# Half of a residual to GpSimd, one W copy to GpSimd, the last gate and projection in column halves, and the calls in a new order

### Which function is being tuned?

```python
# B=4 batches, S=1088 positions, 4 heads x 32 = 128 channels
q_p, k_p = phi(q), phi(k)                      # 64 features of 8 x 8 products
x = (q_p @ (k_p^T v)) / (q_p . sum(k_p) + 1e-6)  # linear attention
u = x + real(fft(fft(x, over S), over 128))
ch = relu(((u - mean) / sqrt(var + 1e-6)) @ w_ch1) @ w_ch2     # 128 -> 512 -> 128
x2 = u + ch
h = relu(x2 @ w_in)                             # 128 -> 1024, split in u, v of 512
v_s = w_spatial @ normalise(v) + b_spatial      # 1088 x 1088, per batch
out = (u * v_s) @ w_out                         # 512 -> 128
```

### What was edited?

1. `residual_next(1)`: the second half of batch 1's residual (positions 544 to 1087) is added by GpSimd, the first half stays on VectorE.
2. `w_tail_copy`: the copy of W's last 64 rows into `w_tb` is made by GpSimd instead of ScalarE; `round_w(8)` keeps only the other copy and stands later in ScalarE's list.
3. The last gate and the last projection are made in two column halves (176 each). The projection multiplies by `wo_last`, the unrounded last 128 rows of `w_out`, loaded once more into the place of the DFT table, instead of by `wo_hi` and `wo_lo`.
4. The calls of all five lists are re-ordered in many places; the two stretches shown are those around item 1.

```diff
+        wo_last = sb("wo_last", [P, DM], over="ds_sb")
+        last_cols = ((0, CHUNKS[NC - 1][1] // 2), (CHUNKS[NC - 1][1] // 2, CHUNKS[NC - 1][1]))
...
+            def load_wo_last():
+
+                sp.wait_ge(dft_cos, 2 * B)
+                sp.wait_ge(dft_sin, 2 * B)
+                sp.dma_start(wo_last[:], w_out[(K2 - 1) * P:K2 * P, :]).then_inc(ld_last, 16)
...
+            def w_tail_copy():
+
+                pool.wait_ge(ld_w[(NT - 1) % 2], 16 * ((NT - 1) // 2 + 2))
+                pool.tensor_copy(w_tb[0:TAIL, :], stage[(NT - 1) % 2][0:TAIL, :]).then_inc(w_copied, 1)
+
+            def residual_next(half):
+
+                pool.wait_ge(sums_done, 4)
+                sums = early(1).sums
+                for x, dst, t, _ in spans_of(1, half):
+                    n = dst.shape[1]
+                    pool.tensor_tensor(dst, dst, sums[:, x, 0, t:t + n], ALU.add).then_inc(half_added, 1)
+                pool.wait_ge(half_added, 2)
+                for x, dst, t, op in spans_of(1, half):
+                    n = dst.shape[1]
+                    last = pool.tensor_tensor(dst, dst, sums[:, x, 1, t:t + n], op)
+                last.then_inc(u_done, 1)
...
                 else:
-                    act.wait_ge(setup, 9)
-                    act.activation(w_tb[0:TAIL, :], stage[n % 2][0:TAIL, :], ACT.Copy)
                     act.activation(w_ta[:], stage[n % 2][:], ACT.Copy).then_inc(w_rounded, 1)
...
+            def gate_half(half):
+
+                i = B * NC * K2 - 1
+                a, z = last_cols[half]
+                dve.wait_ge(u_relu, i + 1)
+                dve.wait_ge(s_done, i + 1)
+                dve.wait_ge(g_used, i - 1)
+                nc.vector.tensor_tensor(gT[:, i % 2, a:z], s_bank(NC - 1, K2 - 1)[:, a:z], u_sb[:, i % 2, a:z],
+                                        ALU.mult).then_inc(gate_done, 1)
...
-                if j == B * NC * K2 - 1:
-                    pe.wait_ge(gate_done, j + 1)
-                    for w in wo_sb:
-                        last = mm(out, w[:, d, :].bitcast(F32), gT[:, j % 2, 0:tn], False, w is wo_sb[1])
...
+            def project_end(half):
+
+                j = B * NC * K2 - 1
+                a, z = last_cols[half]
+                if half == 0:
+                    pe.wait_ge(ld_last, 16)
+                pe.wait_ge(gate_done, j + 1 + half)
+                mm(XP[1][:, a:z], wo_last[:], gT[:, j % 2, a:z], False, half == 1).then_inc(g_used, 1)
```

VectorE's list around the residual of batch 1:

```diff
             cos_sin(1, 0)
+            v_norm(0, 0)
+            cos_sin(1, 1)
             h1_rest(0, 2, 0)
             h1_rest(0, 2, 1)
-            v_norm(0, 0)
-            cos_sin(1, 1)
+            v_stats(0, 1)
+            h1_rest(0, 2, 2)
             residual(1, 0)
-            residual(1, 1)
-            h1_rest(0, 2, 2)
             h1_rest(0, 2, 3)
-            v_stats(0, 1)
```

More of the change, by code:

```diff
@@ L217, in fronts, with spans_of @@
             return min(b + 2, B)
+        def spans_of(b, half):
+            u = stream(b)
+            return (((0, u[:, 0:QS], 0, ALU.add), (1, u[:, HS - 1:QS - 1:-1], 1, ALU.subtract)),
+                    ((0, u[:, HS:HS + QS - 1], 0, ALU.subtract), (1, u[:, S - 1:S - QS:-1], 1, ALU.add)))[half]
         @block.sync
@@ L1065, in _ @@
             dft_copy(3, 2)
-            gate_u(1, 2, 0)
             sines_copy(3, 0)
+            out_copy(1, 1)
+            gate_u(1, 2, 1)
+            x2_round(2, 2)
             sines_copy(3, 1)
-            gate_u(1, 2, 1)
+            u_round(3, 0)
             gate_u(1, 2, 2)
-            out_copy(1, 1)
             g_round(1, 2, 0)
+            u_round(3, 1)
             gate_u(1, 2, 3)
-            u_round(3, 0)
-            u_round(3, 1)
-            u_round(3, 2)
             v_relu_of(2, 0)
+            g_round(1, 2, 1)
             square(3, 0)
             v_std_of(2, 0)
-            v_round_of(2, 0)
+            u_round(3, 2)
             v_relu_of(2, 1)
             v_relu_of(2, 2)
-            g_round(1, 2, 1)
+            v_round_of(2, 0)
             square(3, 1)
             v_std_of(2, 1)
+            deviation(3, 0)
             v_relu_of(2, 3)
-            deviation(3, 0)
+            v_round_of(2, 1)
             v_std_of(2, 2)
@@ L1316, in residual @@
                 dve.wait_ge(sums_done, 2 * b + 2)
-                u, sums = stream(b), early(b).sums
-                spans = (((0, u[:, 0:QS], 0, ALU.add), (1, u[:, HS - 1:QS - 1:-1], 1, ALU.subtract)),
-                         ((0, u[:, HS:HS + QS - 1], 0, ALU.subtract), (1, u[:, S - 1:S - QS:-1], 1, ALU.add)))[half]
-                for x, dst, t, _ in spans:
+                sums = early(b).sums
+                for x, dst, t, _ in spans_of(b, half):
                     n = dst.shape[1]
@@ L1323, in residual @@
                 link(last)
-                for x, dst, t, op in spans:
+                for x, dst, t, op in spans_of(b, half):
                     n = dst.shape[1]
@@ L1492, in _ @@
             h1_rest(1, 1, 1)
[L1493 to L1499 removed]
+            v_norm(0, 6)
+            v_stats(0, 7)
+            v_norm(0, 7)
+            h1_rest(1, 1, 2)
+            v_stats(0, 8)
+            h1_rest(1, 1, 3)
+            b_rest()
             add_mlp(1, 1)
@@ L1516, in _ @@
             features_q(2, 0, 1)
+            weights_nd(2)
             gate(0, 1, 0)
-            weights_nd(2)
             ab_rest(2, 1)
+            features_q(2, 1, 0)
+            gate(0, 1, 1)
             den_invert(2, 0)
-            features_q(2, 1, 0)
             features_q(2, 1, 1)
-            gate(0, 1, 1)
             ab_rest(2, 2)
+            gate(0, 1, 2)
             divide(2, 0)
-            gate(0, 1, 2)
             features_q(2, 2, 0)
+            den_invert(2, 1)
             features_q(2, 2, 1)
-            den_invert(2, 1)
             divide(2, 1)
@@ L1583, in _ @@
             gate(1, 0, 3)
+            features_k(3, 0)
             ab_rest(3, 0)
+            features_k(3, 1)
             features_q(3, 0, 0)
-            features_k(3, 0)
-            features_k(3, 1)
             features_q(3, 0, 1)
             weights_nd(3)
+            gate(1, 1, 0)
             ab_rest(3, 1)
-            gate(1, 1, 0)
             gate(1, 1, 1)
@@ L1692, in _ @@
             gate(3, 2, 2)
-            gate(3, 2, 3)
+            gate_half(0)
+            gate_half(1)
         @block.tensor
@@ L2073, in _ @@
             dft_over_d(1, 2)
-            up(0, 2, 1)
+            down(0, 1, 2)
             down(0, 1, 3)
@@ L2079, in _ @@
             dft_over_s(1, 1, 0)
+            up(0, 2, 0)
+            up(0, 2, 1)
             up(0, 2, 2)
+            down(0, 2, 0)
+            down(0, 2, 1)
+            v_half(0, 2)
             up(0, 2, 3)
-            down(0, 2, 0)
-            v_half(0, 2)
-            down(0, 2, 1)
+            v_half(0, 3)
             down(0, 2, 2)
+            down(0, 2, 3)
             center_u(1, 0)
-            down(0, 2, 3)
-            v_half(0, 3)
+            spatial(0, 0, 2, 0, 1)
+            spatial(0, 0, 0, 0, 1)
             center_u(1, 1)
-            spatial(0, 0, 0, 0, 1)
+            spatial(0, 0, 3, 0, 1)
             spatial(0, 0, 1, 0, 1)
-            spatial(0, 0, 2, 0, 1)
-            spatial(0, 0, 3, 0, 1)
-            center_u(1, 2)
             variance(1, 0)
             v_half(0, 4)
+            spatial(0, 0, 2, 1, 2)
+            spatial(0, 0, 1, 1, 2)
+            spatial(0, 0, 3, 1, 2)
+            center_u(1, 2)
             spatial(0, 0, 0, 1, 2)
-            spatial(0, 0, 1, 1, 2)
             variance(1, 1)
-            spatial(0, 0, 3, 1, 2)
-            spatial(0, 0, 2, 1, 2)
+            v_half(0, 5)
             up(1, 0, 0)
+            spatial(0, 0, 1, 2, 3)
             up(1, 0, 1)
+            spatial(0, 0, 2, 2, 3)
+            v_half(0, 6)
             variance(1, 2)
-            v_half(0, 5)
+            spatial(0, 0, 0, 2, 3)
             up(1, 0, 2)
-            spatial(0, 0, 2, 2, 3)
-            spatial(0, 0, 1, 2, 3)
+            up(1, 0, 3)
             down(1, 0, 0)
-            v_half(0, 6)
-            up(1, 0, 3)
             down(1, 0, 1)
-            spatial(0, 0, 0, 2, 4)
+            spatial(0, 0, 0, 3, 4)
+            spatial(0, 0, 3, 2, 3)
             v_half(0, 7)
@@ L2137, in _ @@
             down(1, 1, 3)
+            spatial(0, 0, 0, 6, 7)
             up(1, 2, 1)
             spatial(0, 0, 3, 5, 6)
-            spatial(0, 0, 1, 6, 8)
+            spatial(0, 0, 2, 6, 7)
+            up(1, 2, 2)
             down(1, 2, 0)
-            up(1, 2, 2)
+            down(1, 2, 1)
             up(1, 2, 3)
-            down(1, 2, 1)
-            spatial(0, 0, 2, 6, 7)
+            spatial(0, 0, 3, 6, 7)
+            spatial(0, 0, 1, 7, 8)
+            spatial(0, 0, 3, 7, 8)
             down(1, 2, 2)
-            spatial(0, 0, 3, 6, 7)
@@ L2235, in _ @@
             v_half(1, 0)
             v_half(1, 1)
-            spatial(0, 2, 3, 0, 1)
-            spatial(0, 2, 2, 4, 5)
             center_u(2, 1)
```

(272 more changed lines are left out.)

898 lines of the change are left out of this document (431 added, 467 removed).

### What did one profiled run look like?

How to read it: one execution, slowest core, us unless ns; L and a number is a source line. 1 busy time by engine, 2 the same in 40 slices (tenths; PEclk the granted TensorE clock), 3 DMA queues, 4 the chain that set the end, 5 groups by cost and what they waited for, 6 DMA issues and landing times.

```text
span 447.6 us, 6698 instructions
## 1 busy us (share of the span) xinstructions
PE 435.1 (97%) x2519; PEld 409.4 (91%) x2519; DVE 220.0 (49%) x483; ACT 208.2 (47%) x457; POOL 157.2 (35%) x160
## 2 busy tenths in 40 slices
PE   8899897999999999999999999999999999999997
PEld 7578786999999999999999999999999999999996
DVE  2667788896353525766433545385531036601000
ACT  3675987774334525653442442665432144522111
POOL 3035953852420204732320120862324125532210
PEclk9999999899999999999999999999999999999999
DMA  7943331000310000000120000000000000000000
GB/s 257 267 158 103 100 100 51 1 2 2 117 41 18 1 0 18 1 18 0 62 95 19 0 2 4 14 16 2 1 0 20 0 18 0 18 0 2 17 18 16
DMA packets 7771, 17.65 MB, mean 39 GB/s; under 512 B 735, under 2 KB 3935, under 8 KB 7649
## 3 DMA queue, kind: packets, MB, share of 16 engines
q1 hardware_dynamic: 7740, 17.23, 12.1%
HBM read 15.00 MB, written 2.23 MB: 38 GB/s over the span
## 4 chain that ended last, share of the span: by engine, by line
PE 88%; DVE 3%; ACT 3%; POOL 3%; DMA 2%; issue 1%; DVEq 0%; ACTq 0%; POOLq 0%
PE spatial L1699 51%; PE hidden L1699 20%; PE front L1699 17%; POOL w_lo L371 2%; DMA stage<-wT 2%; ACT w_hi L579 1%; POOL u_lo L380 0%; DVE early L1226 0%; DVE turned L1224 0%; DVE stream L1326 0%; DVE stream L1322 0%; DVE vn L1387 0%; DVE early L1236 0%; POOL w_lo L365 0%; ACT u_hi L683 0%
## 5 line engine op out<-in xcount | busy, mean ns | idle before, releaser
L1699 PE MATMUL spatial<-w_hi,v_hi 128*128 128x352 f32 (+1 forms) x384 | 128.8, 335 | 0.0
L1699 PE MATMUL spatial<-w_lo,v_hi 128*128 128x352 f32 (+1 forms) x384 | 125.8, 328 | 0.0
L1699 PE MATMUL spatial<-w_hi,v_lo 128*128 128x352 f32 (+1 forms) x384 | 125.8, 327 | 0.0
L401 POOL TENSOR_TENSOR g_lo<-late,g_hi 128x352 fp32r<-128x352 f32 (+1 forms) x47 | 45.9, 980 | 175.8 <-ACT g_hi L752 175.8
L1400 DVE TENSOR_TENSOR late<-spatial,late 128x352 f32<-128x352 f32 (+1 forms) x48 | 25.5, 533 | 102.7 <-PE spatial L1699 64.0
L1699 PEld LDWEIGHTS spatial<-w_hi,v_hi 128*128 128x128 f32 x384 | 72.3, 188 | 2.3 <-DVE late L1400 0.3
L1699 PEld LDWEIGHTS spatial<-w_lo,v_hi 128*128 128x128 f32 x384 | 72.3, 188 | 1.7
L1699 PEld LDWEIGHTS spatial<-w_hi,v_lo 128*128 128x128 f32 x384 | 72.1, 188 | 0.0
L422 POOL TENSOR_TENSOR v_lo<-vn,v_hi 128x512 fp32r<-128x512 f32 x32 | 42.8, 1342 | 48.5 <-ACT v_hi L740 48.5
L752 ACT ACTIVATE g_hi<-late 128x352 fp32r<-128x352 f32 (+1 forms) x47 | 23.5, 502 | 44.8 <-DVE late L1400 44.8
L761 ACT ACTIVATE late<-hidden 128x352 f32<-128x352 f32 (+1 forms) x40 | 18.6, 464 | 40.9 <-PE hidden L1699 25.8
(11 more groups left out here) (222 smaller groups left out, 868.4 us busy)
## 6 DMA issues: line engine op xcount, KB each, us to landing
stage<-wT SPq DMA_DIRECT2D x8, 544.0 KB, 3.7
v_sb<-vN SPq DMA_DIRECT2D x4, 576.0 KB, 5.8
stream<-qT SPq DMA_DIRECT2D x3, 544.0 KB, 6.1
out<-o_sb SPq DMA_DIRECT2D x8, 176.0 KB, 1.8
ds_sb<-dft_s SPq DMA_DIRECT2D x1, 1164.5 KB
early<-kT SPq DMA_DIRECT2D x2, 576.0 KB, 3.8
out<-o_sb SPq DMA_DIRECT2D x4, 192.0 KB, 1.9
early_next<-kT SPq DMA_DIRECT2D x1, 576.0 KB, 7.5
```

What stands on the lines that cost most here:

```text
L401: pool.tensor_tensor(g_part[1][:, i % 2, 0:tn], gT[:, i % 2, 0:tn], g_part[0][:, i % 2, 0:tn].bitcast(F32), ALU.subtract).then_inc(g_split, 1)
L1699: return nc.tensor.matmul(out, lhsT, rhs, start=start, stop=stop)
```

### What were the times without the change?

| what | value |
|---|---|
| time, median of three runs | 448.3 us |
| profiled execution | 449.4 us, its span 447.6 us |
| TensorE (PE) busy | 435.1 us, 97% |
| VectorE (DVE) busy | 220.0 us, 49% |
| ScalarE (ACT) busy | 208.2 us, 47% |
| GpSimd (POOL) busy | 157.2 us, 35% |
| chain that ended last | PE 88%, DVE 3%, ACT 3%, POOL 3%, DMA 2% |

### Faster or slower?

The kernel needs nearly the same time, 0.3% less.

The kernel takes 447.82 us after the change, median of 20 runs (446.51 to 450.26). The kernel before, timed beside it in 20 runs, took 449.76 us, 1.5 us more than the three runs of the start had shown. The ratio is 0.997, 95% interval 0.9957 to 0.9983: the change makes the kernel faster by 0.3%, where 0.85% was forecast (444.5 from 448.3 us). That is 1.4 us by the ratio and 1.9 us by the medians, where 3.8 us was forecast.

The account below looks back on a forecast made before the run. The prediction took TensorE to bound the kernel: 448.3 us, less 2.5 (idle time and clock loss), 0.9 (the end) and 0.4 (other re-orderings), gives 444.5 us, range 441.3 to 448.2.

Parts of the forecast that it names:

- TensorE bounds, and time can be had only in the front and behind the last gate.: Whole kernel: TensorE hardly stops from 84 us to the last gate, so only the front and the end can give time.
- About 1.2 us of the 2.35 us idle time goes.: Front, around batch 1's residual: TensorE waits 1.89 us for h_lo and 0.46 us for u_lo; about 1.2 us goes.
- three groups of matmuls: Front, TensorE's hole at batch 1's residual: down(0,2,2), down(0,2,3) and a v_half should fill it.
- the two halves of the residual at their own rates: Batch 1's residual: GpSimd's four pieces estimated at 2.9 us, against 3.2 us for VectorE's eight.
- Most of the 1.7 us of clock loss goes.: Right behind the idle time: clock at 0.53 and 0.62 costs 1.7 us; most goes, 2.5 us together with the idle time.
- The end gains 0.9 us.: Last gate and projection: one unrounded matmul in halves overlapping the gate takes about 0.3 + 0.75 us, saving 0.9 us.
- The residual itself does not end sooner.: Batch 1's residual: u_round still waits for both halves, GpSimd's estimated at 2.9 us against 3.2 us for VectorE's eight pieces.
- The other re-orderings bring 0.4 us.: Front: the other re-orderings of calls were added to the forecast as a gain of 0.4 us.
- The starting value.: Whole kernel before the change: 448.3 us, from which the forecast gains were subtracted.

### Why the prediction missed: two halves that do not run side by side

The main cause of the small gain: the idle time of TensorE around the residual did not fall. It was 2.35 us before and 2.6 us after, between 70 and 86 us, where 1.2 us less was forecast. In the new order VectorE adds its half of the residual only after GpSimd has ended its own, so the residual lasts from 70.85 to 75.41 us, 4.6 us against 3.15 us before. The sums that it adds were ready 2.3 us sooner, but the first matmul on the finished residual started only 0.8 us sooner.

Side by side would have been no better, since the two engines hinder each other in these adds. With both halves started together, in the old order of calls, VectorE's two pairs of adds took 1.38 and 1.72 us instead of 0.79 us each, GpSimd's 1.96 and 1.67 us instead of 1.49 and 1.40 us, and the residual took 3.75 us on two engines against 3.15 us on VectorE alone. In that run the three items together gained 0.1% (ratio 0.999, 0.9972 to 1.0007). With both halves started together in the new order the kernel took 451.66 us, 3.8 us more than with the halves one after the other.

This follows the rule of the Trainium skill, "SBUF — State Buffer", section "Who interferes with whom": a VectorE instruction with two SBUF inputs contends with a GpSimd instruction that reads SBUF, while one with at most one SBUF input, outside its 2-port performance modes, doesn't. By that rule the traces agree on both sides. The residual's adds (both inputs in SBUF) stretch, VectorE's pairs to 1.7 and 2.2 times their time and GpSimd's to 1.3 and 1.2 times. Two h_lo instructions (one input in PSUM) took 1.01 us beside GpSimd's residual, and the same 1.01 us at the same place with GpSimd idle, in the run with only the split undone. The same page has the two in a lock, with one blocked for the whole of the other's instruction. The single adds fit turns: beside GpSimd, three adds of VectorE in a row ended 0.30 us behind the end of one of GpSimd's.

Point by point:

- **"TensorE bounds, and time can be had only in the front and behind the last gate."** Right. Between the two profiles the span fell by 2.1 us, 0.7 us behind the last gate and 1.4 us ahead of it.
- **"About 1.2 us of the 2.35 us idle time goes."** Wrong; this is the step that failed. TensorE idled 2.6 us between 70 and 86 us after the change. The prediction took three groups of matmuls that should fill the hole, and took the two halves of the residual at their own rates. In the new order VectorE first makes three h_lo and a set of statistics, and starts its half only at 73.79 us, when GpSimd has just ended its own (73.82 us). So the new order avoids the contention, but the halves follow each other. The DFT sums of batch 1 were ready at 70.77 us instead of 73.03 us, 2.3 us sooner, and `center_u(1,0)`, the first matmul on the finished residual, started only 0.8 us sooner (77.10 against 77.92 us): 1.4 us of the lead was lost in between. The longest of the new holes, 0.90 us, is the wait for the v_lo that GpSimd makes behind u_lo. An idle figure also leaves out part of a hole: matmuls of 352 columns start every 0.16 us, and across the hole of 0.63 us the starts are 0.95 us apart, 0.79 us more. So five short holes cost more than two with the same idle sum.
- **"Most of the 1.7 us of clock loss goes."** Right in kind and too large in size. The granted clock was 0.53 and 0.62 in the two windows from 78 to 82 us of the kernel before and 1.00 after. But in the kernel before, the clock fell in only 31 of 55 executions, so even all of it is worth about 31/55 x 1.7 = 1.0 us over many runs. After the change it fell in 1 of 20, the slowest (450.26 us). With the hole filled by 1.4 us of spare matmuls and nothing else changed, the clock stayed up in all 12 runs and the kernel took 448.61 against 449.86 us (ratio 0.9975, 0.9953 to 0.9998). The 24 executions of before without a fall were only 0.45 us faster in the mean than the 31 with one, so how much of the gain is the clock's stays open.
- **"The end gains 0.9 us."** Nearly right: 0.7 us. From the last spatial matmul to the copy out it was 3.01 us before and 2.30 us after, and 2.30 us with the tail changed alone, where the time fell from 449.86 to 448.67 us. The two halves of the gate took 0.59 us and the matmuls 0.83 us, overlapping by 0.1 us only.
- **"The residual itself does not end sooner."** Half right. GpSimd's four pieces took 2.89 us, as estimated (2.9 us), when VectorE was elsewhere. `u_hi` started 0.8 us sooner, because the sums came sooner.
- **"The other re-orderings bring 0.4 us."** Too small where they worked and without effect alone. Between 50 and 60 us TensorE's idle time fell from 2.32 to 0.97 us, 1.35 us, and it did so too in the new order without the split (0.98 and 0.99 us). But that lead was lost again around the residual: the new order without the three items took 451.8 us against 449.86 us (ratio 1.0038, 1.0021 to 1.0056). With only the residual put back on VectorE it took 449.92 us, 2.1 us more than the change. The new order puts three h_lo ahead of the residual; with all eight adds on VectorE behind them, `u_hi` came 1.6 us later than after the change. The order needs the split, and the split needs the order. The parts do not add up: 1.35 us there, 1.7 us of clock in the profile of before and 0.7 us at the end are more than the 2.1 us between the profiles, and where all of the rest went is open.
- **The starting value.** 448.3 us was the median of three runs; 20 runs gave 449.76 us. That alone puts the forecast time 1.5 us too low, beside a forecast gain of 3.8 us against 1.9 us measured by the medians and 1.4 us by the ratio. Of the 3.3 us between 444.5 and 447.82 us, 1.5 us is this slip and 1.9 us the gain that did not come.

What stays open: the share of the copy of W's last rows, which was not timed alone. GpSimd needed 2.16 us for it where ScalarE had needed 1.11 us, but made it at 95.9 us, 18 us ahead of the first matmul that reads it (114.2 us). With the copy, the tail and the new order, but no split, the kernel was 0.26% faster by the ratios than with the new order alone (1.0012 against 1.0038), about 1.2 us. The tail explains 0.7 us of that by the traces; the rest is within the intervals.

### What carries over to other kernels?

When work is split between VectorE and GpSimd, look at where the inputs lie: adds with both inputs in SBUF stretched both engines here until the pair was slower than VectorE alone (3.75 against 3.15 us). Give GpSimd its share while VectorE has work with at most one input in SBUF, as the h_lo here with one input in PSUM, and check in the trace that the contending pieces do not overlap. Then ask what the second piece still waits for: here it came last and set the end. A hole of TensorE that is filled or cut into short ones may be worth it for the clock alone, but count the clock's price by how many executions show the fall, and take a starting value from more than three runs when the gain sought is under 1%.

### What did the runs show that was not expected?

- The loss by contention is net: 3.75 us for the split residual side by side against 3.15 us on one engine, and VectorE spent 3.13 us on half of the adds.
- The same total of idle time can keep or lose the clock. 2.6 us in five holes of 0.30 to 0.90 us left it at 2.4 GHz in 19 of 20 executions; holes of 1.89 and 0.46 us were followed by two windows at 0.53 and 0.62 in the profiled execution, and by the mean clocks there was such a fall in 31 of 55 executions and none in the others, with no change in the program.
- Six spare matmuls in the hole, with nothing else changed, brought 448.61 us (beside 449.86 us), where the whole change brought 447.82 us (beside 449.76 us).
- Normalising `vn` on VectorE took 0.55 us with GpSimd idle and 1.39 us in the kernel after, where GpSimd's `u_lo` starts 0.1 us behind it. In both runs of the new order without the split it took 1.38 us in the same position, so this price comes from the order of the calls and not from the split:

```profile
75.94 1.39 DVE L1420 TENSOR_SCALAR vn<-vn,mv,vr 128x512 f32<-128x512 f32 x1
...
76.04 1.00 POOL L413 TENSOR_TENSOR u_lo<-stream,u_hi 128x384 fp32r<-128x384 f32 x1 [2.23 <-ACT u_hi L717]
```
